# Token columns of the expert tiles: from GpSimd's queue to ScalarE's, one tile on, and a gather loop over tile numbers

## The chip, the cores and the metric

One core of a Trainium2 chip runs the whole program. The metric is the device time of one execution in microseconds (us), as the median of several runs; lower is better.

## The reference, cut to what matters

Three layers over 2304 tokens of width 512: a windowed attention, a top-1 mixture of 8 experts, and a dense feed-forward with a piecewise quadratic. What the change touches is the mixture:

```
e_idx = argmax(x @ w_gate + modality_bias[modality_id], axis=1)
out = zeros((N, D))
for e in range(E):
    mask = e_idx == e
    h = maximum(x[mask] @ w1[e], 0.0)
    out[mask] = gate_w[mask, None] * (h @ w2[e])
```

Each token goes to one expert, so a kernel that computes only what is needed has to sort the tokens by expert, gather their rows, and put the results back in place.

## The kernel before

**Sorting.** The attention writes its tokens to `x_tokens` in DRAM. VectorE (DVE) then works out each token's place, and TensorE turns that into the tile `sorted_tok`: one column per tile of 128 tokens, each holding the token numbers of that tile (L1421). A table `tbl` holds, for each expert, its number of tiles, its first tile number and its first row. VectorE signals `route_done` when the table is complete (L1435).

**The expert stage.** Five engines run loops over the 8 experts and, inside, over an expert's tiles; they meet through semaphores only. In this input 18 tiles are worked on, and they belong to two experts. For tile t:

- GpSimd (POOL) gathers the tile's 128 token rows of 2 KB each from `x_tokens` into the single tile `xt` (`gather_x`, L633). It gathers tiles 0 and 1 ahead of its loop (L636, L638). In the loop it waits for the gather before, copies the column of token numbers to `who` (L651), waits on `xtr_done` until TensorE has transposed the last `xt`, and gathers. Then it stores the column of token numbers to `token_by_row` in DRAM (L659): 128 elements of 4 bytes. Ahead of each such store it waits for the one before to land (`tokrow_st`, L657). For tiles 0 and 1 the loop holds the stores alone, so both stand ahead of the gather of tile 2.
- TensorE (PE) computes the hidden layer of tile t in two halves (`h_part`, L903 to L905, in three passes for float32 precision), transposes the hidden half that ScalarE or VectorE has put into SBUF (L915), transposes the gathered rows of the next tile, t + 1, in `x_transposed(t + 2)` (L888), and then computes the output (`y_part`, L903 to L905 again). The transposes of L888 stand in the middle of the tile, ahead of `y_part`.
- ScalarE (ACT) begins each tile with `y_out(t, row)`: it copies the result of the tile before (VectorE has zeroed the accumulator for t = 0) from PSUM to `y_sb` (L1155), after the earlier store has landed (`y_st`, L1153), and stores 128 rows of 2 KB to `y_sorted` (L1157). Then it applies ReLU to the first hidden half (L1164) and rounds the transposed tiles for the float32 passes. At an expert's first tile it also splits the weights w2 (L1145).
- VectorE computes the low parts that belong to these (L1439, L1449, L1343).
- SyncE (SP) loads the weights: w1 and w2 of the first expert, then those of the next as soon as the first have been split (L455, L460). It then stores the gate values (L500) and loads the columns of the small tiles, `who_s` (L502, 8 transfers of 32 elements).

The result rows lie 128 rows further on in `y_sorted` than in `token_by_row`: the y store of t = 0, which carries zeros, goes to the padding.

**The dense stage.** It works in six groups of 384 rows. SP loads the token numbers (`load_tok`, L476) and the result rows (`load_group`, L479) of a group; POOL gathers the gate values by these numbers (L664) and, later, scatters the finished rows to the output by the same numbers (L694). Group 0 is loaded while the expert stage still runs, once enough rows are stored; group 1 after all y stores have landed (L516). The small tiles of up to 32 tokens per expert are computed in between, and SP stores their columns and results (L495, L497).

Of the kernel before, what the change touches and what calls it, by code (L numbers as in the profile page):

```python
# [31 lines left out]
N = B * S  # L32
DM = H * D
E, F1, F2 = 8, 1024, 2048
# [28 lines left out]
P = 128  # L63
NT = N // P
# [44 lines left out]

def build(nc, q, k, v, mod, w_gate, mod_bias, w1, w2, w_in, w_out, out):  # L110
    x_dram = nc.dram_tensor("x_tokens", [N, DM], f32, kind="Internal").ap()
    tok_dram = nc.dram_tensor("token_by_row", [ROWS, 1], i32, kind="Internal").ap()
# [4 lines left out]
    with ctx:  # L117
# [83 lines left out]
        R = cursor[MASKS]  # L201
# [7 lines left out]
        tbl = at(R, "tbl", [1, 6 * E + 3], i32)  # L209
# [4 lines left out]
        sorted_tok = at(R, "sorted_tok", [P, NC], i32)  # L214
# [99 lines left out]
        tokg_in = [sem("tokg_in0"), sem("tokg_in1")]  # L314
# [74 lines left out]
        def _(sp):  # L389
# [83 lines left out]
                    sp.dma_start(wout_raw[:, ks, :], wov[:, 2 * c:2 * c + 2, :]).then_inc(wo_in[c - KD], 16)  # L473

            def load_tok(g):
                sp.dma_start(tok_g[g % 2], tok_dram[g * TG:(g + 1) * TG, :].rearrange("(j p) d -> p j d", p=P), allow_slow_non_contiguous=True).then_inc(tokg_in[g % 2], 16)  # L476
# [15 lines left out]
            def store_small(n):  # L492
                row = small_row(n)
                sp.wait_ge(sy_ev, n + 1)
                sp.dma_start(tok_dram[bass.ds(row, SR), :], sorted_tok[0:SR, TB + n:TB + n + 1], allow_slow_non_contiguous=True).then_inc(sy_st, 16)  # L495
                for lane in range(SLANES):
                    sp.dma_start(ys_dram[bass.ds(row + P, SR), lane * SD:(lane + 1) * SD], ys[lane * SR:(lane + 1) * SR, :]).then_inc(sy_st, 16)  # L497

            sp.wait_ge(gate_ev, 1)
            sp.dma_start(gate_dram.rearrange("(c p) d -> c (p d)", p=QP), gate_t).then_inc(gate_st, 16)  # L500
            for n in range(E):
                sp.dma_start(who_s[n // SLANES][n % SLANES * SR:(n % SLANES + 1) * SR, :], sorted_tok[0:SR, TB + n:TB + n + 1],  # L502
                             allow_slow_non_contiguous=True).then_inc(who_s_in, 16)
            sp.wait_ge(tokrow_st, 16 * FIRST_ROWS)
            load_tok(0)
            sp.wait_ge(y_st, 16 * FIRST_ROWS + 16)
            load_group(0)
# [6 lines left out]
            for c in range(4, 8):  # L514
                load_wo(c)
            sp.wait_ge(y_st, all_stored)  # L516
            sp.sem_inc(tick, 1)
            for g in range(NG - 2):
                sp.wait_ge(yt_tr, 3 * g + 3)
# [23 lines left out]
        def _(pool):  # L543
# [88 lines left out]
            def gather_x(which):  # L632
                pool.indirect_dma_start(out=xt, out_offset=None, in_=x_dram,  # L633
                                        in_offset=bass.IndirectOffsetOnAxis(ap=which, axis=0)).then_inc(x_in, 16)

            gather_x(sorted_tok[:, 0:1])  # L636
            pool.wait_ge(xtr_done, 2)
            gather_x(sorted_tok[:, 1:2])  # L638
            pool.wait_ge(route_done, 1)
            with pool.Fori(0, E) as e:  # L640
                tiles = pool.value_load(tbl[0:1, bass.ds(e, 1)], min_val=0, max_val=NT)
                first = pool.value_load(tbl[0:1, bass.ds(e + E, 1)], min_val=0, max_val=NT + E - 1)
                off = pool.value_load(tbl[0:1, bass.ds(e + 2 * E, 1)], min_val=0, max_val=N)
                with pool.If(tiles > 0):
                    with pool.Fori(0, tiles) as i:
                        row = nc.s_assert_within(off + i * P, 0, N, skip_runtime_bounds_check_because="a tile starts inside its expert's rows")
                        number = nc.s_assert_within(first + i, 0, TB - 1, skip_runtime_bounds_check_because="there are at most TB tiles")
                        with pool.If(number > 1):
                            pool.wait_ge(x_in, number * 16)
                            pool.sem_inc(tick, 1)  # L650
                            nc.gpsimd.tensor_copy(who, sorted_tok[:, bass.ds(number, 1)]).then_inc(who_in, 1)  # L651
                            pool.wait_ge(who_in, number)
                            pool.wait_ge(xtr_done, number + 1)
                            pool.sem_inc(tick, 1)
                            gather_x(who)
                        with pool.If(number > 0):
                            pool.wait_ge(tokrow_st, number * 16)  # L657
                            pool.sem_inc(tick, 1)
                        pool.dma_start(tok_dram[bass.ds(row, P), :], sorted_tok[:, bass.ds(number, 1)], allow_slow_non_contiguous=True).then_inc(tokrow_st, 16)  # L659
# [395 lines left out]
        def _(act_e):  # L1055
# [59 lines left out]


            act_e.sem_inc(y_st, 16)
            act_e.wait_ge(kt_zero, 4)
            for i in range(4):
                item(0, ("q", i), {("q", i): (i % 2, i, None)})  # L1120
# [30 lines left out]
            def y_out(t, row):  # L1151

                act_e.wait_ge(y_st, t * 16 + 16)  # L1153
                act_e.wait_ge(y_done, t + 1)
                nc.scalar.activation(y_sb, bank[5][:, :], ACT.Copy).then_inc(y_ev, 1)  # L1155
                act_e.wait_ge(y_ev, t + 1)
                act_e.dma_start(ys_dram[bass.ds(row, P), :], y_sb).then_inc(y_st, 16)  # L1157

            def tile(t, row, loaded):

# [104 lines left out]
        def _(dve):  # L1265
# [283 lines left out]
```

## Time and profile before

| | |
|---|---|
| median of 3 runs | 870.35 us (869.32 to 872.0) |
| profiled execution | 864.1 us, of which the span of instructions is 862.5 us |
| granted TensorE clock, mean over the span | 0.968 |
| TensorE busy | 793.4 us (92%) |
| VectorE, ScalarE, GpSimd busy | 359.1 us (42%), 320.9 us (37%), 127.1 us (15%) |

All places in time below are microseconds from the start of the span of the profiled execution. "Releaser" is what ended an engine's wait. A granted clock of 1.00 is TensorE's full 2.4 GHz, 0.50 is 1.2 GHz. "SPq" and "ACTq" rows are the issue of a DMA by that engine; "to landing" counts from the start of the issue until the last part of the transfer has signalled. The expert stage runs from about 163 us to about 394 us, the dense stage from there to the end.

### The profile page before, as it was taken

How to read it: one execution, taken by the hardware profiler on the slowest of the kernel's cores; microseconds unless marked ns; L12 is line 12 of the kernel's file. 1: busy time of each engine (PE TensorE's matmuls, PEld its weight loads, DVE VectorE, ACT ScalarE, POOL GpSimd, SP SyncE). 2: the span in 40 equal slices, each digit the busy share in tenths (PEclk: the TensorE clock that was granted, in tenths of full speed). 3: DMA queues.
4: the chain of work that ended last, by engine and by line, in shares of the span. 5: the costliest groups of instructions: out<-in, count | busy, mean ns of one | idle time of the engine just before them, and what ended most of it. 6: DMA issues, size and time to landing. Idle time of an engine off the chain costs nothing.

```text
span 862.5 us, 15950 instructions
## 1 busy us (share of the span) xinstructions
PE 793.4 (92%) x5987; PEld 674.9 (78%) x5988; DVE 359.1 (42%) x689; ACT 320.9 (37%) x623; POOL 127.1 (15%) x190
## 2 busy tenths in 40 slices
PE   5889993569999999898999999999999999999993
PEld 4668772458888888687888888888888888999993
DVE  2657776621222123424544434343443434354441
ACT  3446551412222223324544433443433334344431
POOL 2452251111111111122100110110011000001001
PEclk9989997689999999999999999999999999999997
DMA  8989832862111112631143433333344233100000
GB/s 178 193 210 239 228 105 65 280 135 49 37 49 37 49 42 80 129 139 37 38 145 123 172 128 99 138 135 104 131 177 159 100 112 124 40 2 37 1 1 36
DMA packets 90040, 92.32 MB, mean 107 GB/s; under 512 B 57924, under 2 KB 63812, under 8 KB 89476
## 3 DMA queue, kind: packets, MB, share of 16 engines
q1 hardware_dynamic: 81332, 71.91, 29.0%
q0 software_dynamic: 5920, 14.70, 5.6%
q10 hardware_dynamic: 2736, 4.98, 1.6%
q8 instruction: 36, 0.59, 0.3%
q14 instruction: 16, 0.13, 0.1%
HBM read 76.61 MB, written 14.96 MB: 106 GB/s over the span
## 4 chain that ended last, share of the span: by engine, by line
PE 82%; DVE 4%; DMA 4%; issue 3%; ACT 3%; SPq 2%; POOL 1%; POOLq 0%; ACTq 0%; DVEq 0%
PE bank L903 21%; PE bank L905 21%; PE bank L904 21%; PE bank L826 2%; PE bank L804 2%; PE bank L986 2%; PE bank L968 2%; PE bank L788 2%; PE bank L915 2%; DMA xt<-x_tokens,who 1%; PE bank L747 1%; DMA kn<-in_k 1%; DMA token_by_row<-sorted_tok 1%; PE bank L998 1%; PE bank L742 1%
## 5 line engine op out<-in xcount | busy, mean ns | idle before, releaser
L1230 ACT ACTIVATE above<-bank,minus 128x384 f32<-128x384 f32 x96 | 55.8, 582 | 175.1 <-DVE ramp L1507 175.1
L1515 DVE TENSOR_TENSOR ramp<-ramp,above 128x384 f32<-128x384 f32 x96 | 53.6, 558 | 103.5 <-ACT ramp L1231 103.5
L1449 DVE TENSOR_TENSOR hT_l<-bank,hT_h 128x512 fp32r<-128x512 f32 x36 | 24.9, 691 | 142.7 <-ACT hT_h L1149 142.7
L1519 DVE TENSOR_TENSOR g_l<-ramp,g_h 128x384 fp32r<-128x384 f32 x96 | 53.6, 558 | 73.0 <-ACT g_h L1251 73.0
L1507 DVE TENSOR_SCALAR ramp<-bank 128x384 f32<-128x384 f32 x96 | 53.4, 556 | 66.1 <-PE bank L905 66.1
L1251 ACT ACTIVATE g_h<-ramp 128x384 fp32r<-128x384 f32 x96 | 50.4, 525 | 72.4 <-DVE ramp L1515 42.0
L903 PE MATMUL bank<-yT_a,win_h 128*128 128x384 f32 x192 | 64.7, 337 | 0.7 <-DVE yT_a L1500 0.7
L694 POOL DMA_INDIRECT out_tokens<-o_sb,tok_g x18 | 17.7, 981 | 321.8 <-ACT o_sb L1258 318.2
L905 PE MATMUL bank<-yT_a,win_l 128*128 128x384 f32 x192 | 64.8, 337 | 0.0
L905 PE MATMUL bank<-yT_b,win_l 128*128 128x384 f32 x192 | 64.8, 337 | 0.0
L903 PE MATMUL bank<-yT_b,win_h 128*128 128x384 f32 x192 | 64.7, 337 | 0.0
L903 PE MATMUL bank<-w_h,xT_h 128*128 128x512 f32 x144 | 58.8, 408 | 6.2 <-DVE w_l L1439 3.5
L904 PE MATMUL bank<-yT_b,win_h 128*128 128x384 f32 x192 | 64.5, 336 | 0.0
L904 PE MATMUL bank<-yT_a,win_h 128*128 128x384 f32 x192 | 64.5, 336 | 0.0
L903 PE MATMUL bank<-w_h,hT_h 128*128 128x512 f32 x144 | 59.9, 416 | 0.6 <-DVE hT_l L1449 0.6
L1231 ACT ACTIVATE ramp<-ramp,half 128x384 f32<-128x384 f32 x96 | 58.2, 606 | 0.0
L903 PE MATMUL bank<-wo_h,g_h 128*128 128x512 f32 x144 | 58.0, 403 | 0.0
L903 PE MATMUL bank<-w_h,g_h 128*128 128x512 f32 x144 | 57.6, 400 | 0.2 <-DVE g_l L1519 0.2
L905 PE MATMUL bank<-w_h,g_l 128*128 128x512 f32 x144 | 56.9, 395 | 0.0
L905 PE MATMUL bank<-w_h,xT_l 128*128 128x512 f32 x144 | 56.8, 395 | 0.0
L904 PE MATMUL bank<-w_l,xT_h 128*128 128x512 f32 x144 | 56.8, 395 | 0.0
L904 PE MATMUL bank<-w_l,g_h 128*128 128x512 f32 x144 | 56.7, 394 | 0.0
(224 smaller groups left out, 1620.0 us busy)
## 6 DMA issues: line engine op xcount, KB each, us to landing
sw<-in_moe_w SPq DMA_DIRECT2D x64, 512.0 KB, 5.6
raw<-in_moe_w SPq DMA_DIRECT2D x16, 512.0 KB, 7.2
y_sorted<-y_sb ACTq DMA_DIRECT2D x19, 256.0 KB, 5.1
qn<-in_q SPq DMA_DIRECT2D x32, 144.0 KB, 2.7
kn<-in_k SPq DMA_DIRECT2D x32, 144.0 KB, 3.0
yraw<-y_sorted SPq DMA_DIRECT2D x6, 768.0 KB, 6.5
win_raw<-in_moe_w_in SPq DMA_DIRECT2D x4, 1024.0 KB, 6.7
vn<-in_v SPq DMA_DIRECT2D x32, 80.0 KB, 3.6
```

The source lines that it names most:

```text
L694: pool.indirect_dma_start(out=out, out_offset=bass.IndirectOffsetOnAxis(ap=tok_g[g % 2][:, j, :], axis=0), in_=o_sb[:, j, :], in_offset=No ...
L788: last[h] = pe.matmul(bank[h][PQ * g:PQ * g + PQ, j * nk:(j + 1) * nk], QT[u % 2][rows, at_:at_ + PQ], KT[u % 2][rows, at_:at_ + nk], star ...
L903: pe.matmul(dst, ah, bh, start=start, stop=False)
L904: pe.matmul(dst, ah, bl, start=False, stop=False)
L905: return pe.matmul(dst, al, bh, start=False, stop=stop)
L1230: nc.scalar.activation(above[f % 2], u_bank[f % 3][:, 0:TG], ACT.Relu, bias=minus1).then_inc(r_done, 1)
L1231: nc.scalar.activation(ramp[f % 2], ramp[f % 2], ACT.Square, bias=half, scale=0.5).then_inc(sq_done, 1)
L1251: nc.scalar.activation(g_h[f % 2], ramp[f % 2], ACT.Copy).then_inc(gh_done, 1)
L1449: nc.vector.tensor_tensor(hT_l[:, cs, :].rearrange("p c t -> p (c t)"), bank[3 + half_][:, :], hT_h[:, cs, :].rearrange("p c t -> p (c t)" ...
L1507: nc.vector.tensor_scalar(ramp[f % 2], u_bank[f % 3][:, 0:TG], -1.0, 1.0, ALU.max, ALU.min).then_inc(c_done, 1)
L1515: nc.vector.tensor_tensor(ramp[f % 2], ramp[f % 2], above[f % 2], ALU.add).then_inc(g_done, 1)
L1519: nc.vector.tensor_tensor(g_l[f % 2], ramp[f % 2], g_h[f % 2].bitcast(f32), ALU.subtract).then_inc(gl_done, 1)
```

## The change

The store of a tile's token column leaves GpSimd's loop and goes to ScalarE's queue, behind the y store, in `y_out`. Since `y_out(t)` handles the result of tile t - 1, `sorted_tok` gets a zero column in front (VectorE, one memset), so that column t is now the column of tile t - 1, and `token_by_row` gets 128 rows of padding in front, so that both stores use the same row. ScalarE waits for the token store before (`tokrow_st`) ahead of each new one. There are now 19 such stores, one with each y store. GpSimd's loop over experts and their tiles, with three table reads per expert, becomes one loop over tile numbers from 2, with one table read ahead of it; its body holds the waits, the copy to `who` and the gather. SP's wait ahead of `load_tok(0)` grows by 16, and a wait for all token stores stands behind that for all y stores.

```diff
-                sp.dma_start(tok_g[g % 2], tok_dram[g * TG:(g + 1) * TG, :]...
+                sp.dma_start(tok_g[g % 2], tok_dram[g * TG + P:(g + 1) * TG + P, :]...
-            sp.wait_ge(tokrow_st, 16 * FIRST_ROWS)
+            sp.wait_ge(tokrow_st, 16 * FIRST_ROWS + 16)
             load_tok(0)
...
             sp.wait_ge(y_st, all_stored)
+            sp.sem_inc(tick, 1)
+            sp.wait_ge(tokrow_st, all_stored)
             sp.sem_inc(tick, 1)
...
-            gather_x(sorted_tok[:, 0:1])
+            gather_x(sorted_tok[:, 1:2])
             pool.wait_ge(xtr_done, 2)
-            gather_x(sorted_tok[:, 1:2])
+            gather_x(sorted_tok[:, 2:3])
             pool.wait_ge(route_done, 1)
-            with pool.Fori(0, E) as e:
-                tiles = pool.value_load(tbl[0:1, bass.ds(e, 1)], min_val=0, max_val=NT)
-                first = pool.value_load(tbl[0:1, bass.ds(e + E, 1)], min_val=0, max_val=NT + E - 1)
-                off = pool.value_load(tbl[0:1, bass.ds(e + 2 * E, 1)], min_val=0, max_val=N)
-                with pool.If(tiles > 0):
-                    with pool.Fori(0, tiles) as i:
...
-                        with pool.If(number > 1):
-                            pool.wait_ge(x_in, number * 16)
-                            pool.sem_inc(tick, 1)
-                            nc.gpsimd.tensor_copy(who, sorted_tok[:, bass.ds(number, 1)]).then_inc(who_in, 1)
-                            pool.wait_ge(who_in, number)
-                            pool.wait_ge(xtr_done, number + 1)
-                            pool.sem_inc(tick, 1)
-                            gather_x(who)
-                        with pool.If(number > 0):
-                            pool.wait_ge(tokrow_st, number * 16)
-                            pool.sem_inc(tick, 1)
-                        pool.dma_start(tok_dram[bass.ds(row, P), :], sorted_tok[:, bass.ds(number, 1)]...).then_inc(tokrow_st, 16)
             n_tiles = pool.value_load(tbl[0:1, 4 * E:4 * E + 1], min_val=NT - 2, max_val=NT + E - 1)
+            with pool.Fori(2, n_tiles) as i:
+                number = nc.s_assert_within(i, 2, TB - 1, ...)
+                pool.wait_ge(x_in, number * 16)
+                pool.sem_inc(tick, 1)
+                nc.gpsimd.tensor_copy(who, sorted_tok[:, bass.ds(number + 1, 1)]).then_inc(who_in, 1)
+                pool.wait_ge(who_in, number)
+                pool.wait_ge(xtr_done, number + 1)
+                pool.sem_inc(tick, 1)
+                gather_x(who)
...
             act_e.sem_inc(y_st, 16)
+            act_e.sem_inc(tokrow_st, 16)
...
                 act_e.wait_ge(y_ev, t + 1)
                 act_e.dma_start(ys_dram[bass.ds(row, P), :], y_sb).then_inc(y_st, 16)
+                act_e.wait_ge(tokrow_st, t * 16 + 16)
+                stored = nc.s_assert_within(t, 0, TB, ...)
+                act_e.dma_start(tok_dram[bass.ds(row, P), :], sorted_tok[:, bass.ds(stored, 1)]...).then_inc(tokrow_st, 16)
...
+            nc.vector.memset(sorted_tok[:, 0:1], 0)
             dve.wait_ge(sort_done, 1)
-            nc.vector.tensor_scalar(sorted_tok, bank[3][:, 0:NC], float(MID), None, ALU.add).then_inc(sorted_ev, 1)
+            nc.vector.tensor_scalar(sorted_tok[:, 1:1 + NC], bank[3][:, 0:NC], float(MID), None, ALU.add).then_inc(sorted_ev, 1)
```

## Rows read from the trace of the kernel before

**Rows 1.** The page's chain that ended last, its lines by share
```profile
PE bank L903 21%; PE bank L905 21%; PE bank L904 21%; PE bank L826 2%; PE bank L804 2%; PE bank L986 2%; PE bank L968 2%; PE bank L788 2%; PE bank L915 2%; DMA xt<-x_tokens,who 1%; PE bank L747 1%; DMA kn<-in_k 1%; DMA token_by_row<-sorted_tok 1%; PE bank L998 1%; PE bank L742 1%
```

**Rows 2.** The chain from 140 to 400 us: start, length, what
```profile
165.38 10.32 DMA token_by_row<-sorted_tok
...
178.34 12.41 DMA xt<-x_tokens,who
190.79 1.12 PE bank L888 x4
```

**Rows 3.** PE's waits, 140 to 400 us: total us, times, longest
```profile
PE bank L888 <- DMA xt<-x_tokens,who: 6.7, 1, 6.7
```

**Rows 4.** PE in order of time: start, length, instruction
```profile
170.52 0.60 PE L888 MATMUL bank<-ident,xt 128*128 128x128 f32 x4
...
183.43 0.39 PE L904 MATMUL bank<-w_l,xT_h 128*128 128x512 f32 x1
183.65 0.40 PE L905 MATMUL bank<-w_h,xT_l 128*128 128x512 f32 x1
...
204.47 0.60 PE L888 MATMUL bank<-ident,xt 128*128 128x128 f32 x4
...
216.74 0.60 PE L888 MATMUL bank<-ident,xt 128*128 128x128 f32 x4
```

**Rows 5.** POOL in order of time: start, length, instruction, idle before it
```profile
159.59 1.10 POOL L633 DMA_INDIRECT xt<-x_tokens,sorted_tok  x1 [3.70 <-PE bank L888]
...
177.24 0.19 POOL L651 COPY who<-sorted_tok 128x1 int32 x1
...
192.73 1.00 POOL L633 DMA_INDIRECT xt<-x_tokens,who  x1 [1.56 <-PE bank L888]
```

**Rows 6.** ACT in order of time: start, length, instruction, idle before it
```profile
179.03 0.34 ACTq L1157 DMA_DIRECT2D y_sorted<-y_sb  x1
...
198.76 0.60 ACT L1155 ACTIVATE y_sb<-bank 128x512 f32<-128x512 f32 x1 [4.19 <-PE bank L905]
199.59 0.35 ACTq L1157 DMA_DIRECT2D y_sorted<-y_sb  x1
201.48 0.60 ACT L1164 ACTIVATE h_sb<-bank 128x512 f32<-128x512 f32 x1 [2.12 <-PE bank L905]
...
408.82 0.58 ACT L1230 ACTIVATE above<-bank,minus 128x384 f32<-128x384 f32 x1 [2.48 <-DVE ramp L1507]
```

**Rows 7.** DMA issues of three short stretches (159, 164 and 179 us): last number us to landing
```profile
xt<-x_tokens,sorted_tok POOLq DMA_INDIRECT x1, 6.8
...
y_sorted<-y_sb ACTq DMA_DIRECT2D x1, 256.0 KB, 5.1
...
y_sorted<-y_sb ACTq DMA_DIRECT2D x1, 256.0 KB, 17.7
```

**Rows 8.** DMA issues of the whole execution: count, KB, median us to landing
```profile
xt<-x_tokens,who POOLq DMA_INDIRECT x16, 3.4
...
token_by_row<-sorted_tok SPq DMA_DIRECT2D x8, 0.1 KB, 1.9
```

**Rows 9.** Landing of token_by_row (first), y_sorted (second), 218 to 345 us
```profile
DMA to landing us min/median/max: 2.6/7.9/10.0
...
DMA to landing us min/median/max: 4.5/5.1/6.8
```

**Rows 10.** Stages: busy PE, PEld, DVE, ACT, POOL, then clock, DMA share, GB/s
```profile
180.00:188.00 8.00, 4.05 (x20) 3.02 (x18) 1.38 (x2) 1.20 (x2) 0.48 (x1) 0.93 0.99 123
...
191.00:194.00 3.00, 3.00 (x13) 2.56 (x12) 0.69 (x1) 0.63 (x2) 1.18 (x2) 0.55 0.01 1
```

**Rows 11.** SP's DMA issues in order of time: start, length
```profile
176.43 1.92 SPq L460 DMA_DIRECT2D raw<-in_moe_w  x4
...
409.86 0.37 SPq L476 DMA_DIRECT2D tok_g<-token_by_row  x1
```

**Rows 12.** DVE in order of time: start, length, instruction, idle before it
```profile
453.32 1.27 DVE L1494 TENSOR_SCALAR yraw<-yraw,gate_g 128x512 f32<-128x512 f32 x3
```

More of the change, by code:

```diff
@@ L111, in build @@
     x_dram = nc.dram_tensor("x_tokens", [N, DM], f32, kind="Internal").ap()
-    tok_dram = nc.dram_tensor("token_by_row", [ROWS, 1], i32, kind="Internal").ap()
+    tok_dram = nc.dram_tensor("token_by_row", [P + ROWS, 1], i32, kind="Internal").ap()
     gate_dram = nc.dram_tensor("gate_by_token", [N, 1], f32, kind="Internal").ap()
@@ L213, in build @@
         who = at(R, "who", [P, 1], i32)
-        sorted_tok = at(R, "sorted_tok", [P, NC], i32)
+        sorted_tok = at(R, "sorted_tok", [P, 1 + NC], i32)
         gate_t = at(R, "gate_t", [NR, QP], f32)
@@ L475, in load_tok @@
             def load_tok(g):
-                sp.dma_start(tok_g[g % 2], tok_dram[g * TG:(g + 1) * TG, :].rearrange("(j p) d -> p j d", p=P), allow_slow_non_contiguous=True).then_inc(tokg_in[g % 2], 16)
+                sp.dma_start(tok_g[g % 2], tok_dram[g * TG + P:(g + 1) * TG + P, :].rearrange("(j p) d -> p j d", p=P), allow_slow_non_contiguous=True).then_inc(tokg_in[g % 2], 16)
             def load_group(g):
@@ L494, in store_small @@
                 sp.wait_ge(sy_ev, n + 1)
-                sp.dma_start(tok_dram[bass.ds(row, SR), :], sorted_tok[0:SR, TB + n:TB + n + 1], allow_slow_non_contiguous=True).then_inc(sy_st, 16)
+                sp.dma_start(tok_dram[bass.ds(row + P, SR), :], sorted_tok[0:SR, 1 + TB + n:2 + TB + n], allow_slow_non_contiguous=True).then_inc(sy_st, 16)
                 for lane in range(SLANES):
@@ L501, in _ @@
             for n in range(E):
-                sp.dma_start(who_s[n // SLANES][n % SLANES * SR:(n % SLANES + 1) * SR, :], sorted_tok[0:SR, TB + n:TB + n + 1],
+                sp.dma_start(who_s[n // SLANES][n % SLANES * SR:(n % SLANES + 1) * SR, :], sorted_tok[0:SR, 1 + TB + n:2 + TB + n],
                              allow_slow_non_contiguous=True).then_inc(who_s_in, 16)
-            sp.wait_ge(tokrow_st, 16 * FIRST_ROWS)
+            sp.wait_ge(tokrow_st, 16 * FIRST_ROWS + 16)
             load_tok(0)
@@ L634, in gather_x @@
                                         in_offset=bass.IndirectOffsetOnAxis(ap=which, axis=0)).then_inc(x_in, 16)
-            gather_x(sorted_tok[:, 0:1])
+            gather_x(sorted_tok[:, 1:2])
             pool.wait_ge(xtr_done, 2)
-            gather_x(sorted_tok[:, 1:2])
+            gather_x(sorted_tok[:, 2:3])
             pool.wait_ge(route_done, 1)
-            with pool.Fori(0, E) as e:
-                tiles = pool.value_load(tbl[0:1, bass.ds(e, 1)], min_val=0, max_val=NT)
-                first = pool.value_load(tbl[0:1, bass.ds(e + E, 1)], min_val=0, max_val=NT + E - 1)
-                off = pool.value_load(tbl[0:1, bass.ds(e + 2 * E, 1)], min_val=0, max_val=N)
-                with pool.If(tiles > 0):
-                    with pool.Fori(0, tiles) as i:
-                        row = nc.s_assert_within(off + i * P, 0, N, skip_runtime_bounds_check_because="a tile starts inside its expert's rows")
-                        number = nc.s_assert_within(first + i, 0, TB - 1, skip_runtime_bounds_check_because="there are at most TB tiles")
-                        with pool.If(number > 1):
-                            pool.wait_ge(x_in, number * 16)
-                            pool.sem_inc(tick, 1)
-                            nc.gpsimd.tensor_copy(who, sorted_tok[:, bass.ds(number, 1)]).then_inc(who_in, 1)
-                            pool.wait_ge(who_in, number)
-                            pool.wait_ge(xtr_done, number + 1)
-                            pool.sem_inc(tick, 1)
-                            gather_x(who)
-                        with pool.If(number > 0):
-                            pool.wait_ge(tokrow_st, number * 16)
-                            pool.sem_inc(tick, 1)
-                        pool.dma_start(tok_dram[bass.ds(row, P), :], sorted_tok[:, bass.ds(number, 1)], allow_slow_non_contiguous=True).then_inc(tokrow_st, 16)
@@ L660, in _ @@
-            n_tiles = pool.value_load(tbl[0:1, 4 * E:4 * E + 1], min_val=NT - 2, max_val=NT + E - 1)
+            n_tiles = pool.value_load(tbl[0:1, 4 * E:4 * E + 1], min_val=NT - 2, max_val=NT + E - 1)
+            with pool.Fori(2, n_tiles) as i:
+                number = nc.s_assert_within(i, 2, TB - 1, skip_runtime_bounds_check_because="there are at most TB tiles")
+                pool.wait_ge(x_in, number * 16)
[5 more added lines that the diff above has]
+                gather_x(who)
@@ L1157, in y_out @@
                 act_e.dma_start(ys_dram[bass.ds(row, P), :], y_sb).then_inc(y_st, 16)
+                act_e.wait_ge(tokrow_st, t * 16 + 16)
+                stored = nc.s_assert_within(t, 0, TB, skip_runtime_bounds_check_because="there are at most TB tiles")
+                act_e.dma_start(tok_dram[bass.ds(row, P), :], sorted_tok[:, bass.ds(stored, 1)], allow_slow_non_contiguous=True).then_inc(tokrow_st, 16)
             def tile(t, row, loaded):
```

## The prediction

> **What bounds the kernel now.** I read the page's chain that ended last first. Most of it is matmuls: three lines of TensorE carry 21% each [rows 1]. So the end is set by TensorE nearly everywhere, and removing POOL or ACT time as such buys nothing. But two pieces of 1% each stand among them, and both are what the change touches: the store of a token column and the gather of `xt`.
>
> The chain of the expert stage says where they are. The store of tile 0's column (10.32 us from 165.38) is followed by the gather of tile 2 (12.41 us from 178.34), and that by TensorE's transposes at 190.79 [rows 2]. The table of waits gives TensorE one wait for this gather, 6.7 us long [rows 3]. After it the tiles follow each other at a fixed step, from 204.47 to 216.74, that is 12.27 us [rows 4]; no other tile's gather appears among TensorE's waits for `who`. So the loss is one event at the beginning of the stage and not a toll per tile.
>
> Why is that gather late? POOL issues the gather of tile 1 at 159.59 [rows 5]. Then come the table reads (nothing else stands between that gather's end at 160.69 and 165.38), the store of tile 0's column, its landing at 165.38 + 10.32 = 175.70, the store of tile 1's column, and only then the copy to `who` at 177.24 and the gather at 178.34 [rows 2, 5]. The buffer `xt` had been free since TensorE's transposes at 170.52 [rows 4]. POOL waited for a landing that no one else needed.
>
> **The part that pays: the gather of tile 2.** In the new loop POOL has, between the gathers of tiles 1 and 2, one table read, a wait for the first of them, the copy of 0.19 us and the wait for TensorE. The gather of tile 1 landed 6.8 us after 159.59, at 166.4 [rows 5, 7]. So POOL is ready by about 167 and then waits for the transposes, that start at 170.52 and take 0.60 us modelled, or about 0.44 by the chain's steps. I put the gather at 171.1, which is 7.2 us earlier than now. It lands after 3.4 us (median of its kind) to 12.4 us (the slow one itself) [rows 2, 8]: between 174.5 and 183.5.
>
> It is needed when the hidden layer of tile 1 ends. The last of its matmuls starts at 183.65; matmuls here start 0.22 to 0.23 us apart, so the next instruction could start at 183.88 [rows 4]. Even the slowest landing is ahead of that. So the wait goes: 190.79 - 183.88 = 6.91 us.
>
> A second sum comes with it. From the late transposes at 190.79 to the next at 204.47 TensorE took 13.68 us, against the 12.27 of a tile in step [rows 2, 4], so 1.41 us more. The stage from 191 to 194 was granted a clock of 0.55, mostly the lower of the two levels, 1.2 GHz, right after 7 us without work [rows 10]; 3 us at 0.55 is a loss of 3 x 0.45 = 1.35 us, which is that 1.41 within rounding. With no idle time there I expect the clock to stay at 2.4 GHz. Together: 204.47 - (183.88 + 12.27) = 8.32 us.
>
> Everything behind this point is paced by TensorE, and the weights of the second expert are loaded a hundred microseconds ahead of their use. So I let the 8.32 us pass through to the end.
>
> **What ScalarE gets.** Per tile: a wait, a few register instructions and a DMA issue. Two issues of this queue took 0.34 and 0.35 us [rows 6]; with the registers I take 0.45, bounded below by 0.34 and above by what would still fit. In a tile in step the y store's issue ends at 199.94 and ReLU starts at 201.48, having waited for TensorE [rows 6]. So 1.5 us are free there, 1.1 after the new issue. The cover would be gone from 1.5 us on, and each 0.5 us beyond it would cost about 15 x 0.5 = 7.5 us over the tiles in step. The last `y_out` has 2.48 us of idle time behind it, 0.34 of it the y store's issue [rows 6]; that fits also. I cost this at nothing.
>
> **What the new wait on ScalarE can cost.** Queued behind it are ReLU of the first hidden half, both roundings and the w2 split; TensorE waits for the transposes that need ReLU. The store of a column has to land before `y_out` comes again: 12.27 us, plus the 1.1 just counted, plus about 0.5 that ReLU's result waits for TensorE, so 13.9 us from its issue. The trace of before does not show a 512-byte store of 128 elements on ScalarE's queue. Its bounds: SP's store of 32 such elements lands in 1.9 us [rows 8], POOL's of 128 in 2.6 to 10.0 with a median of 7.9 [rows 9]. Below nothing it cannot be. In line behind the y store (4.5 to 6.8 us [rows 9]) the sum is at worst 16.8 minus 0.5 between the issues, 16.3; at the medians 7.9 + 5.1 - 0.5 = 12.5. I take 8, as the nearest row, POOL's, moves the same elements: hidden.
>
> **The y store of tile 0, which comes early now.** `y_out(2)` copies after the y store issued at 179.03 has landed. That one took 17.7 us, although the one at 164 took 5.1 [rows 6, 7]. Today this is hidden, since `y_out(2)` starts at 198.76. It will want to start at 198.76 - 8.32 = 190.44, with about 1.6 us before TensorE feels it, so at 192.0 at the latest: 13.0 us from the issue. What made it slow? From 180 to 188 the DMA engines were busy at 0.99 but moved only 123 GB/s [rows 10], with SP's 2 MB of w2 issued from 176.43 ahead of it [rows 11] and POOL's store of tile 1's column, issued at 176.58, landing through that stretch. With the change that column store is issued after the y store, at about 179.8, and can no longer slow what is in front of it. I expect it to land within 5.1 us, the row at 164, to some 10 us, my estimate for 256 KB behind what is left of w2 at full rate; hence hidden.
>
> The Trainium skill speaks against the hope that a change of issuer helps as such: "DMA: Bandwidth & Descriptors", section "Issuing engines are not separate DMA queues", says that all issuers share the same 16 DMA engines, and that another issuer saves only its own issue time. By that rule alone the sum would be the 0.56 us of POOL issues that nobody waits for, thus nothing. What the trace shows there is a wait in program order, and I keep to the trace.
>
> **The next gather.** The gather of tile 3 moves from 192.73 [rows 5] to about 184.5, into the end of w2, the column store of tile 1 and the `who_s` loads. It is needed at 183.88 + 12.27 = 196.15, 11.6 us later. At 3.4 it is early; at the 12.4 of the slow one TensorE waits 0.8 us and perhaps loses the 1.4 of the clock again. I take nothing, and keep 2.2 as a bound.
>
> **Small things.** VectorE's memset of one column stands ahead of its wait for TensorE's sorting matmuls; uncovered it would cost about 0.2, as the nearest row of one column, POOL's copy of 0.19 [rows 5]. SP's `load_tok(0)` now comes with `load_group(0)`, still tens of microseconds before POOL needs it. The new wait of SP delays `load_tok(1)`, now at 409.86 [rows 11], by the column store's landing, up to 10 us; its data is first used after a gate gather, at 453.32 [rows 12]. POOL's own 18 stores and its loads per expert vanish from an engine that otherwise waits for TensorE.
>
> **The rivals.**
> - A, the forecast: wait and low clock gone, nothing takes their place. 8.3 us.
> - B, the gather of tile 3 is late instead. 8.3 - 2.2 = 6.1 us. For it: a slow stretch of 8 us in the DMA engines. Against it: no other 2 MB load starts then.
> - C, the y store still takes 17.7 us. ScalarE is held until 196.7; TensorE waits 196.7 - 192.0 = 4.7 us and loses 1.4 of clock. 8.3 - 6.1 = 2.2 us remain. For it: the measured 17.7, if it is w2 and not the column store that slows it. It decides from 13.0 us on.
> - D, no gain: the gather of tile 2 is as late as now because the DMA engines, not POOL's order, set it. It would have to take 19.7 us from 171.1, more than any gather here.
>   The rule quoted above from the Trainium skill's "DMA: Bandwidth & Descriptors" points to this one.
> - E, slower: the column store on ScalarE's queue lands later than 13.9 us after its issue in every tile. At 16.3 us that is 2.4 x 15 = 36 us lost against 8.3 gained, net 28. It turns the sign at 13.9 + 8.3/15 = 14.5 us. For it: elements of 4 bytes are slow on POOL, and they queue behind 256 KB. Against it: SP's 1.9 us, and the medians' 12.5.
>
> **How the numbers follow.** The profiled execution took 864.1 us for a span of 862.5, and the median of the runs is 870.35, 0.7% above it; nothing in the trace says where that difference lies. I assume the same event there and subtract the same amount. A: 864.1 - 8.3 = 855.8 for a profile, 870.35 - 8.3 = 862.0 for the median. B 864.2, C 868.1, D 870.4, E 898. Chances: A 0.72, B 0.08, C 0.09, D 0.04, E 0.07. A and B make 0.80; with the runs' own scatter of about 1.5 us, which also covers a gain somewhat over 8.3, the range is 859.5 to 866.5. Bound of what can be told from no change: 0.3%, 2.6 us, so 867.7. A and B are faster, C lies on the border and I halve it: faster 0.84, same 0.09, slower 0.07.
>
> **What would show it.** Right: the gather of tile 2 starts near 171, TensorE's waits lose the line for `who`, L888 follows at 12.27 us from 183.9 on, the clock stays at 1.00 through 191 to 194, and the new store's issue lies between the y store's and ReLU, with ReLU still released by TensorE 2.1 us after `y_sb`'s copy. Wrong: a wait of ReLU or `y_sb` for a DMA near 191 (C), a gather landing after 196 (B), ScalarE waiting for `token_by_row` in every tile and L888 at more than 12.27 us (E).

## The result, and the profile after

The change made the kernel faster by more than forecast: 858.37 us median (855.84 to 861.0, 4 runs) against 871.17 us (869.32 to 872.97, 4 runs), a ratio of 0.985 with a 95% interval of 0.982 to 0.989. That is 12.8 us where 862.0, a gain of 8.3 us, was forecast, and it lies outside the range of 859.5 to 866.5. The profiled execution took 858.0 us for a span of 855.9; by the forecast it was 855.8 for the execution. Profile against profile the gain is only 6.1 us. An execution takes 1.6 us more than its span in the kernel before and 2.1 us in the changed one, in every profile; why is not known. So two questions are open: did the mechanism work as said, and where does the rest come from?

The page's chain comes first, as in [rows 1]; line numbers have moved by 9 or less.

```profile
PE bank L894 22%; PE bank L896 22%; PE bank L895 22%; SPq L397 4%; SPq L410 2%; PE bank L977 2%; PE bank L959 2%; PE bank L906 2%; SPq L403 1%; SPq L404 1%; PE bank L989 1%; SPq L408 1%; PE bank L879 1%; DMA kn<-in_k 1%; DVE w_l L1435 0%
```

The two DMA pieces of [rows 1] are gone. TensorE's waits from 140 to 400 us (total, times, longest) have no line for the gather `who` any more, where [rows 3] had 6.7 us; the three longest are:

```profile
PE bank L886 <- DVE by_lo L1412: 11.9, 2, 10.7
PE bank L879 <- DMA xt<-x_tokens,sorted_tok: 3.8, 1, 3.8
PE bank L894 <- DVE w_l L1435: 3.5, 1, 3.5
```

GpSimd in order of time, against [rows 5] (this execution runs 2.0 us later from its first transposes on, 160.23 against 158.20):

```profile
161.62 0.98 POOL L635 DMA_INDIRECT xt<-x_tokens,sorted_tok  x1 [3.89 <-PE bank L879]
169.24 0.18 POOL L647 COPY who<-sorted_tok 128x1 int32 x1 [6.64 <-DMA xt<-x_tokens,sorted_tok]
173.61 1.07 POOL L635 DMA_INDIRECT xt<-x_tokens,who  x1 [4.19 <-PE bank L879]
182.95 0.18 POOL L647 COPY who<-sorted_tok 128x1 int32 x1 [8.27 <-DMA xt<-x_tokens,who]
186.97 0.98 POOL L635 DMA_INDIRECT xt<-x_tokens,who  x1 [3.84 <-PE bank L879]
```

And TensorE's transposes, tile by tile, against [rows 4]:

```profile
172.22 0.60 PE L879 MATMUL bank<-ident,xt 128*128 128x128 f32 x4
...
185.58 0.60 PE L879 MATMUL bank<-ident,xt 128*128 128x128 f32 x4
...
197.86 0.60 PE L879 MATMUL bank<-ident,xt 128*128 128x128 f32 x4
```

The transposes that stand in tile 0, 1 and 2 are called those of tile 0, 1 and 2 here. The gather of tile 2 starts 1.4 us after the transposes of tile 0 (before: 7.8 us) and has landed 9.1 us later, ahead of its use. From tile 0's transposes to tile 2's are 197.86 - 172.22 = 25.64 us, against 204.47 - 170.52 = 33.95 before. That is 8.31 us, the forecast 8.32. The clock did not fall either (length, busy PE, PEld, DVE, ACT, POOL, clock, DMA share, GB/s), against 0.55 in [rows 10]:

```profile
184.00:191.00 7.00, 7.00 (x38) 5.86 (x37) 2.77 (x4) 1.80 (x3) 0.98 (x1) 1.00 1.04 222
191.00:204.00 13.00, 13.00 (x65) 10.76 (x64) 2.77 (x4) 2.99 (x5) 1.16 (x2) 1.00 0.42 48
```

ScalarE carries the column store without loss, even where its issue is slow. Against [rows 6]:

```profile
192.14 0.60 ACT L1147 ACTIVATE y_sb<-bank 128x512 f32<-128x512 f32 x1 [4.19 <-PE bank L896]
192.97 0.35 ACTq L1149 DMA_DIRECT2D y_sorted<-y_sb  x1
193.51 1.29 ACTq L1152 DMA_DIRECT2D token_by_row<-sorted_tok  x1
194.86 0.60 ACT L1159 ACTIVATE h_sb<-bank 128x512 f32<-128x512 f32 x1 [2.12 <-PE bank L896]
```

The issue of the column store took 1.29 us here and 0.66 one tile earlier, in heavy DMA traffic, and 0.34 to 0.41 in the later tiles but for two near the end (1.05 and 1.32). ReLU still waited for TensorE, not for the store: 0.06 us were left in this tile. The landing of all DMAs that touch `token_by_row`, 200 to 345 us:

```profile
DMA to landing us min/median/max: 4.1/7.0/9.8
```

The 4.1 is not a store: it is SyncE's load of `tok_g`, which reads the same tensor. The column stores alone took 6.6 to 9.8 us here, and the largest of all, issued at 181.26, took 12.0. That is short of the 13.9 us at which a store would have held ScalarE.

One thing this first profile does not show. The y store of tile 0's result, issued at 180.72, landed in 6.9 us here, but in 10.9 to 12.3 us in the other four profiles of the changed kernel (experiment 2). In three of them `y_out(2)` does wait for it, the sign of rival C, as in the fourth (below it ReLU):

```profile
192.54 0.60 ACT L1147 ACTIVATE y_sb<-bank 128x512 f32<-128x512 f32 x1 [5.20 <-DMA y_sorted<-y_sb]
...
194.30 0.60 ACT L1159 ACTIVATE h_sb<-bank 128x512 f32<-128x512 f32 x1 [1.16 <-PE bank L896]
```

ScalarE is then about 1 us late, which the 2.12 us of idle time before ReLU absorb: TensorE's step over this tile is 12.28 us there too. So the early stage pays what was forecast, with less room on ScalarE. The rest must lie in other places, or in the kernel before.

### The profile page after: what moved, and what is told of

It reads as the page before. It is cut to its first block, busy times and chain, and to the rows that moved or that the text cites. A ratio compares the mean times of both kernels' runs of the same rounds, so it can differ in the third digit from the quotient of the medians.

```text
span 855.9 us, 15723 instructions
## 1 busy us (share of the span) xinstructions
PE 796.3 (93%) x5987; PEld 676.9 (79%) x5988; DVE 359.6 (42%) x690; ACT 321.3 (38%) x623; POOL 116.6 (14%) x171
## 4 chain that ended last, share of the span: by engine, by line
PE 75%; SPq 11%; DVE 5%; issue 4%; ACT 2%; DMA 1%; ACTq 0%; POOL 0%; DVEq 0%
PE bank L894 22%; PE bank L896 22%; PE bank L895 22%; SPq L397 4%; SPq L410 2%; PE bank L977 2%; PE bank L959 2%; PE bank L906 2%; SPq L403 1%; SPq L404 1%; PE bank L989 1%; SPq L408 1%; PE bank L879 1%; DMA kn<-in_k 1%; DVE w_l L1435 0%
```

## The experiments

Every kernel was timed against the kernel before on its own chip. Seven of them are one of the two kernels unchanged, with a profile of its own, since a gain read from one pair of profiles turned out to be the weak point.

**1. The kernel before, three times more.** No edit.

> The kernel before, unchanged, taken once more with a profile. It measures how far two sets of runs of one program stand apart, and how typical the first profile of it was (864.1 us, against 869.3 to 873.0 in the timed runs). Theory 1 (the wait for the gather of tile 2 is the whole gain, and in most runs it is longer than the 6.9 us of the first profile): a profile of 868 to 873 us shows TensorE's wait for the gather of tile 2 at 10 to 15 us. Theory 2 (the gain has a second part elsewhere): the wait is again 6 to 8 us in a profile of 868 to 873 us, and another stretch is longer. Theory 3 (runs scatter by the attention stage, and the 12.8 us are partly chance): the profile lies anywhere between 864 and 873 us and the difference sits before 150 us.

870.29 us median, ratio 1.0007 (0.998 to 1.0034). Profile 868.99 us, wait for the gather 6.9 us, so not the 10 to 15 of theory 1. Of the 4.9 us that its span is longer than in the first profile, 0.6 lie between the transposes of tiles 0 and 2, and 3.3 ahead of them.

> The kernel before once more, for a third profile. So far two profiles show the stretch from the transposes of L888 in tile 0 to those in tile 3 at 33.95 and 34.59 us, against 25.65 us in the changed kernel. If the wait for the gather of tile 2 varies and explains the timed runs that are slower than the profiles, it is above 36 us in one of them; if not, it is again 34 to 35 us and the rest of a difference stands elsewhere.

872.67 us, ratio 1.0046 (1.0015 to 1.0078), although nothing differs; so differences of half a per cent between two comparisons mean nothing here. Its profile took 875.77 us and shows the long form of the wait. TensorE's wait in the stage:

```profile
PE bank L888 <- DMA xt<-x_tokens,who: 11.3, 1, 11.3
```

GpSimd's gather and copy, and TensorE's transposes, in order of time:

```profile
182.30 1.00 POOL L633 DMA_INDIRECT xt<-x_tokens,who  x1 [0.91 <-POOL who L651]
189.87 0.55 POOL L659 DMA_DIRECT2D token_by_row<-sorted_tok  x1 [6.56 <-DMA token_by_row<-sorted_tok]
199.96 0.18 POOL L651 COPY who<-sorted_tok 128x1 int32 x1 [9.55 <-DMA xt<-x_tokens,who]
```

```profile
174.91 0.60 PE L888 MATMUL bank<-ident,xt 128*128 128x128 f32 x4
...
199.77 1.12 PE L888 MATMUL bank<-ident,xt 128*128 128x128 f32 x4 [11.34 <-DMA xt<-x_tokens,who]
```

The issue is where it was, 7.4 us behind the transposes of tile 0, but the landing takes 17.4 us instead of 12.4. Two of its stages (columns as above):

```profile
183.00:190.00 7.00, 5.44 (x26) 4.15 (x25) 1.39 (x2) 1.35 (x3) 0.44 (x2) 1.00 1.10 51
...
200.00:204.00 4.00, 4.00 (x14) 3.41 (x14) 1.01 (x2) 1.19 (x2) 1.72 (x3) 0.50 0.13 24
```

While tile 1's column store lands, the DMA engines are busy throughout and move 51 GB/s, against 123 in [rows 10]. The clock costs more too: 1.2 GHz for all of 200 to 204, and 14.89 us to the next transposes where a tile in step takes 12.28, so 2.6 us against the 1.4 of the first profile. This loss does not simply follow the length of the wait (experiment 3: 2.9 us behind a wait of 4.9).

> The kernel before, for a fourth profile. The stretch from L888 in tile 0 to tile 3 was 33.95, 34.59 and 39.75 us in the first three. If it really varies with the landing of one gather, it lies between 33.5 and 41 us, and the whole time moves with it one for one, plus 1 to 2 us for the clock.

868.38 us, ratio 0.9985 (0.9945 to 1.0026); wait 6.2 us, profile 866.67 us. The stretch from tile 0's transposes to tile 2's is thus 33.95, 34.59, 39.75 and 33.66 us in four profiles of one program: mean 35.5, median 34.3. The mean rests on one long wait in four.

**2. The changed kernel, four times more.** No edit.

> The changed kernel, unchanged, taken once more. All theories: no wait of TensorE for the gather of tile 2. Theories 1 and 2: again about 12 to 13 us faster than the kernel before. Theory 3: nearer to 8.3 us faster, ratio about 0.990.

857.2 us, ratio 0.9873 (0.983 to 0.9915).

> The changed kernel once more, for a third profile. All theories: that stretch at 25.6 to 25.7 us, GpSimd's last drain at 6.6 us, and the wait at the change of expert again longer than before by about 1.5 us with the clock at the lower level behind it.

860.56 us (2 runs), ratio 0.9894 (0.9832 to 0.9956).

> The changed kernel once more, as the control for the run beside it and for the wait behind the last kernel with more stores on GpSimd: median 857 to 860 us. L888 steps from tile 0 to tile 3 25.6 us, drain 6.6 us.

859.79 us, ratio 0.9876 (0.9824 to 0.9928).

> The changed kernel as the control on the same chip: 857 to 861 us, drain 6.61 us, 25.6 us from L888 in tile 0 to tile 3.

858.51 us, ratio 0.9851 (0.9815 to 0.9888). In all five profiles the stretch is 25.64 us within 0.01. So the gain of this stretch is 8.0 to 14.1 us, by which execution of the kernel before one takes, 9.85 us by the mean and 8.6 by the median.

**3. The gather of tile 2 late again, in the changed kernel.**

```diff
+            pool.wait_ge(x_in, 32)
+            nc.gpsimd.tensor_copy(who, sorted_tok[:, 3:4]).then_inc(who_in, 1)
+            pool.wait_ge(who_in, 2)
+            pool.wait_ge(xtr_done, 3)
+            pool.wait_ge(y_ev, 2)
+            gather_x(who)
-            with pool.Fori(2, n_tiles) as i:
+            with pool.Fori(3, n_tiles) as i:
...
```

> The changed kernel, with only the gather of tile 2 held back until ScalarE has copied the result of tile 0 (about 8 us later, where the kernel before had it). Theory 1: the whole gain goes, to within 2 us of the kernel before if the gather lands as late as there; if it lands in some 6 us, TensorE waits about 1 to 4 us and 2 to 5 us of the gain go. Theory 2: at least the second part, about 4.5 us, stays in any case. Rival from the prediction (the order on POOL does not matter, the DMA engines set it): no change against the changed kernel.

866.54 us, ratio 0.9965 (0.9928 to 1.0002); the changed kernel beside it had 857.2. So one late gather takes 9.3 of the 12.3 us back. GpSimd's gather, then TensorE's transposes:

```profile
181.34 0.98 POOL L635 DMA_INDIRECT xt<-x_tokens,who  x1 [13.92 <-ACT y_sb L1153]
```

```profile
190.71 1.12 PE L885 MATMUL bank<-ident,xt 128*128 128x128 f32 x4 [4.88 <-DMA xt<-x_tokens,who]
```

It was issued 9.0 us behind tile 0's transposes and landed in 9.3 us; the stretch is 33.55 us. I had expected 2 to 5 us for a landing of some 6, and the whole gain for one as late as in the kernel before (12.4); it landed between the two, the wait was 4.9, and the clock behind it took 2.9 more (15.13 us for a tile of 12.28). In the profile that is 7.9 us of stretch, in the timed runs 9.3. The rival that the order on GpSimd does not matter is refuted.

**4. w2 of the second expert later.** SP waits two tiles before it loads these 2 MB; nothing else is touched, in the kernel before and in the changed one.

```diff
                     sp.wait_ge(w2_lo, split)
                     sp.sem_inc(tick, 1)
+                    with sp.If(act > 0):
+                        sp.wait_ge(xtr_done, 6)
+                        sp.sem_inc(tick, 1)
```

> The kernel before, with only the second expert's w2 (2 MB) loaded two tiles later, once tile 3's rows have been transposed twice over, so that it does not meet the gather of tile 2; POOL's order and its column stores are untouched. Theory 5 (the gather of tile 2 is issued late because of POOL's order, 7 us, and lands late because w2's traffic and the column store share the engines with it): it is issued where it was, but lands within 4 to 6 us, so TensorE's wait shrinks from 6.9 to 11.3 us to under 1.5, and most of the gain of the change, 7 to 10 us, comes without the change. Rival (the column store of tile 1 on POOL's own queue holds the gather, w2 has no part): the landing stays at 10 to 12 us and the kernel within 2 us of before.

864.46 us, ratio 0.9896 (0.9845 to 0.9947). Of the stage, GpSimd's gather, TensorE's wait, and the DMA rate:

```profile
184.54 1.01 POOL L636 DMA_INDIRECT xt<-x_tokens,who  x1 [0.91 <-POOL who L654]
```

```profile
PE bank L891 <- DMA xt<-x_tokens,who: 2.3, 1, 2.3
```

```profile
184.00:193.00 9.00, 7.39 (x35) 5.76 (x33) 1.38 (x2) 1.79 (x3) 1.56 (x2) 1.00 0.47 43
```

More than half of the change's gain (6.9 of 11.5 us beside it) comes with GpSimd's order and stores left alone. The landing is 9.1 us, not the 4 to 6 expected, with hardly any other traffic, but behind the column store in the same queue. The four profiles of the kernel before have 11.7 to 17.4 there, so by this one profile w2 adds about 3 to 8 us, and behind the column store the gather takes 9 even without it. With neither ahead of it, some 4 us before w2 and 5 before a column store, the gather of tile 2 in experiments 5 and 6 landed in 3.4 and 3.5 us. ScalarE's y store, issued at 186.36 here, still took 13.9 us, against 16.5 to 18.6 with w2.

> The changed kernel with w2 of the second expert late as well. Theory 5: no wait is left to remove, so the same as the changed kernel within 1 us, but the gather of tile 3 lands in under 6 us instead of 8. If some of the changed kernel's slower runs come from that gather meeting w2, its runs lie closer together.

861.97 us, ratio 0.9868 (0.9814 to 0.9922), beside 859.79 for the changed kernel: the gather of tile 3 lands earlier (within 5.3 us), nothing is gained and the runs do not lie closer together (855.2 to 866.2, beside 857.0 to 866.0). So that gather meeting w2 is not what scatters the changed kernel's runs.

**5. The order on GpSimd alone, with the stores left on its queue.** In the loop over experts each gather now stands two tiles ahead of its column store:

```diff
+            gather_tile(2)
...
                         with pool.If(number > 0):
+                            with pool.If(n_tiles > number + 2):
+                                gather_tile(ahead)
                             pool.wait_ge(tokrow_st, number * 16)
                             pool.sem_inc(tick, 1)
                         pool.dma_start(tok_dram[bass.ds(row, P), :], sorted_tok[:, bass.ds(number, 1)]...
```

> The kernel before, with the column stores left on POOL's queue and in its loop over experts, but each gather issued two tiles ahead of its column store instead of behind the store of the tile before. Theory 1: the same time as the changed kernel (ratio to the kernel before 0.984 to 0.989), for the order on POOL is all that matters. Theory 2 (moving the stores off POOL's queue gives a part of its own): 4 us or so slower than the changed kernel.

870.68 us, ratio 1.0012 (0.9982 to 1.0043), where I had expected the changed kernel's time. The early stretch is repaired (13.35 and 12.28 us, as in the changed kernel), but the column stores now lag behind the gathers, and the last two stand in front of the gather of the first small tiles:

```profile
PE bank L894 <- DMA xt<-x_tokens,who_s: 6.2, 1, 6.2
```

```profile
374.43 0.56 POOL L666 DMA_DIRECT2D token_by_row<-sorted_tok  x1 [7.93 <-DMA token_by_row<-sorted_tok]
382.35 0.54 POOL L666 DMA_DIRECT2D token_by_row<-sorted_tok  x1 [7.36 <-DMA token_by_row<-sorted_tok]
390.75 1.00 POOL L679 DMA_INDIRECT xt<-x_tokens,who_s  x1 [7.86 <-issue]
```

**6. The same, and that gather ahead of the last two stores** (the `who_s[0]` gather moved into the loop at `number == n_tiles - 2`).

> As order_only (column stores on GpSimd's queue, each gather two tiles ahead of its store), and the gather of the first small tiles ahead of the last two column stores as well, which took 6.2 us of wait in order_only. Theory 1 with theory 4: no wait of TensorE for a gather, and 1.5 us slower than the changed kernel for the longer drain, so about 859 us. If the queue of the column stores itself matters: slower than 861 us.

868.81 us, ratio 0.9996 (0.9967 to 1.0025), where about 859 was expected. The wait moves on once more, to the gate gathers and the scaling that follow on GpSimd:

```profile
PE bank L1014 <- POOL yraw L697: 10.3, 1, 10.3
```

In neither of the two orders tried was there a place in GpSimd's program where a landing of 7 to 8 us per column could be waited for at no cost. On ScalarE's queue the next wait for it comes 12.3 us later, when it has landed.

**7. GpSimd's last drain.** From the first instruction of the dense stage on ScalarE (at 408.82 us in the kernel before, [rows 6]) to the end, the seven profiled executions so far with the column stores on GpSimd need 453.64 to 453.69 us, and the seven without 452.18 to 452.24. The difference is one piece: behind the last scatter of the output stands a DRAIN of GpSimd, 8.080 us long in every profile with the column stores on GpSimd, 6.615 us in every profile without. A DRAIN counts as no engine's busy time and stands in no row; what the rows show is the gap from the last scatter's end to the end of the span, 862.5 - 852.34 = 10.16 us before and 855.9 - 847.19 = 8.71 after:

```profile
851.37 0.97 POOL L694 DMA_INDIRECT out_tokens<-o_sb,tok_g  x1 [0.30 <-issue]
```

```profile
846.22 0.97 POOL L685 DMA_INDIRECT out_tokens<-o_sb,tok_g  x1 [0.30 <-issue]
```

Three kernels change the number of GpSimd's DMAs and nothing of the expert stage. First 18 more column stores, to a spare tensor, four or five per group, while GpSimd is idle:

```diff
+                if 1 <= g <= 4:
+                    for n in range((0, 4, 8, 13)[g - 1], (4, 8, 13, 18)[g - 1]):
+                        if n:
+                            pool.wait_ge(spare_st, 16 * n)
+                        pool.dma_start(spare_dram[n * P:(n + 1) * P, :], sorted_tok[:, n + 1:n + 2]...).then_inc(spare_st, 16)
+                    pool.wait_ge(spare_st, 16 * (4, 8, 13, 18)[g - 1])
```

> The changed kernel, with 18 column stores of 128 elements more on GpSimd's queue, to a spare tensor, four or five in each of the groups 1 to 4 of the dense stage, where GpSimd waits for some 60 us. In both kernels GpSimd ends with a drain: 8.08 us long before, 6.61 us after. Theory 4 (the drain grows with the number of DMAs that GpSimd has issued, and the 18 stores that left its queue are 1.47 us of the gain): the drain is 8.08 us again, and the kernel 1.5 us slower than the changed one. Rival (the drain depends on something else of the loop): 6.61 us and no difference.

Drain 8.080 us. 863.12 us, ratio 0.9943 (0.9909 to 0.9976), 2.6 us above the changed kernel beside it (of which there are only two runs) where 1.5 was expected; its runs lie between 858.2 and 870.3 us. Its profile took 858.16, with 0.5 us lost in group 3 beside the drain.

Then the same with 16 elements in place of 128 (`sorted_tok[0:16, ...]`):

> The changed kernel with 18 more stores on GpSimd's queue, as more_pool, but of 16 elements each instead of 128. Theory 4a (per DMA): the drain is 8.08 us again. Theory 4b (per packet or element): between 6.61 and 8.08, nearer to 6.8 if it goes by elements. The time is 0 to 1.5 us above the changed kernel.

Drain 8.080 us again, with 5920 packets on GpSimd's queue in both. 861.45 us, ratio 0.9885 (0.9845 to 0.9926), beside 858.51 for the changed kernel: 2.9 us, where up to 1.5 was expected.

Last, 24 DMAs fewer: SyncE issues the stores of the attention's tokens.

```diff
-                pool.dma_start(xb[0:whole, 0:DM // 2]...).then_inc(xo_st[0], 16)
-                pool.dma_start(xb[whole:S, 0:DM // 2], ...).then_inc(xo_st[0], 16)
...
-                        pool.dma_start(xd[c, r], ...).then_inc(xo_st[1], 16)
+                    if u == 1:
+                        sp.wait_ge(o_ev, done_p)
+                        store_p(prev)
+                    if u == 3:
+                        sp.wait_ge(o_ev, done_d)
+                        store_d(prev)
```

> The changed kernel, with the 24 stores of the attention's tokens to x_tokens (144 to 512 KB each) issued by SyncE instead of GpSimd, behind the same waits. Theory 4a (the drain costs 81 ns per DMA that GpSimd issued): the drain is 6.61 - 24 x 0.0814 = 4.66 us and the kernel up to 2 us faster than the changed one, if the attention stage does not lose by SyncE's loads waiting behind the stores. Theory 4b (it goes by the packets of its queue, 2.5 ns each): a different figure, by the packets that leave the queue. If the drain is not touched: 6.61.

Drain 4.655 us, where 4.66 was expected per DMA; by packets (1728 fewer, at the 2.5 ns each that 1.465 us for 576 packets gives) I estimate 2.2. With 98, 80 and 56 DMAs issued by GpSimd the drains are 8.080, 6.615 and 4.655 us: 0.0815 us for each and 0.1. But 859.98 us, ratio 0.9866 (0.9829 to 0.9904), is no gain over 858.51: its expert stage starts at 166.7 us instead of 157.7 to 161.5 (some of that may be scatter, as two kernels of experiment 4 started at 164), with a lower clock in the attention (1.00 in the changed kernel for the same 40 us):

```profile
80.00:120.00 40.00, 35.99 (x538) 29.10 (x538) 23.31 (x54) 19.54 (x50) 13.86 (x16) 0.83 0.88 194
```

No version beat the changed kernel.

**The account.** Means over four profiles of the kernel before and five of the changed one, in us:

| stretch | before | changed | gain |
|---|---|---|---|
| start to first transposes of `xt` | 160.6 (158.2 to 162.3) | 159.4 (157.7 to 161.5) | 1.2 |
| to those of tile 0 | 12.6 | 12.6 | 0.0 |
| tile 0 to tile 2 | 35.5 (33.7 to 39.8) | 25.64 | 9.85 |
| change of expert | 15.7 (15.3 to 16.8) | 16.9 (16.7 to 16.9) | -1.2 |
| GpSimd's drain | 8.08 | 6.615 | 1.47 |
| span | 867.3 | 856.1 | 11.2 |
| execution less span | 1.6 | 2.1 | -0.5 |

The first row is scatter of the attention, which the change does not touch; the other kernels here start at 158.5 to 166.7. The change of expert is a loss that I did not expect: TensorE waits as long as before, but comes back at the lower clock. Before, then after, at that place:

```profile
348.70 0.49 PE L903 MATMUL bank<-w_h,xT_h 128*128 128x512 f32 x1 [2.77 <-issue]
349.03 0.39 PE L904 MATMUL bank<-w_l,xT_h 128*128 128x512 f32 x1
```

```profile
342.18 0.79 PE L894 MATMUL bank<-w_h,xT_h 128*128 128x512 f32 x1 [2.74 <-issue]
342.77 0.63 PE L895 MATMUL bank<-w_l,xT_h 128*128 128x512 f32 x1
```

One of the four profiles of the kernel before has it too (16.83 us), so it can come without the change; but the other three are the only ones without it, as the five of the changed kernel and the eight of the other versions all have it (16.7 to 16.9). Why it comes or not is left open.

## Why the prediction was wrong

- **What bounds the kernel, and the part that pays.** Right. The gather starts right behind the transposes of tile 0, TensorE's wait and the low clock there are gone, and against the same profile the stretch shortens by 8.31 us, forecast 8.32.
- **The size of that term.** Here the forecast failed. It took the 6.91 us of wait and 1.41 us of clock from one execution and subtracted them from the median of others ("I assume the same event there and subtract the same amount"). The event varies: 6.2 to 11.3 us of wait in four profiles, 33.7 to 39.8 us for the stretch. The gain that was forecast as 8.32 is 8.0, 8.3 and 8.9 us by three of them and 14.1 by the fourth, a mean of 9.85. The 6 us between that profile and the median, which the prediction named and could not place, were a warning that executions of this program differ, and not a measure of the event: the third profile's span is 11.7 us longer than the first's, half of it (5.8) in this stretch, the second's 4.9 longer with 0.6 of it here.
- **A term put at nothing.** GpSimd's drain is shorter by 81 ns for each of the 18 DMAs it no longer issues: 1.47 us of the span, shown by three kernels. The prediction had valued GpSimd's stores at nothing, because they "vanish from an engine that otherwise waits for TensorE"; the end of the kernel waits for GpSimd. Outside the span 0.5 us are lost again, which the prediction did not have either.
- **"I let the 8.32 us pass through".** Not all of it arrived: by the mean 1.2 us are lost to the clock at the change of expert, though it is not shown that the change causes this.
- **What ScalarE gets, and the new wait.** Right at no cost, but with less room than thought: I took 0.45 us for the wait, the registers and the issue, with 1.5 free, and issues took up to 1.32 us in the first profile and 1.65 in one tile of the third, where ReLU began 0.3 us later and TensorE's step stayed at 12.27. The landing was 6.6 to 9.8 us in step, I had taken 8. The 2.6 us that the prediction gives as the least for GpSimd's stores [rows 9] is SyncE's load of `tok_g`; the least store there took 7.1.
- **The y store (rival C).** The time of 5.1 to 10 us was too short in four of five profiles: 6.9, 12.1, 10.9, 12.3 and 12.3 us, against 13.0 of cover. That rival C cost nothing was close, and partly luck: ScalarE waited in three of them, TensorE in none. In the kernel before it took 16.5 to 18.6 us, and 13.9 with w2 moved away, so w2 alone had not made it slow.
- **The next gather (rival B).** It took 6.7 to 8.2 us in five profiles and was early enough in all.
- **Rivals D and E** did not come. D was that the DMA engines, not the order on GpSimd, set the gather; late_gather refutes it. The rule of the Trainium skill, "DMA: Bandwidth & Descriptors", section "Issuing engines are not separate DMA queues", that another issuer saves only its own issue time, pointed to it. These runs differ from that sum of nothing by 9.5 to 12.8 us: what moved with the stores were their waits in GpSimd's program order. Experiments 5 and 6, where the stores stay on GpSimd and the time stays at 869 to 871, show the same from the other side.

9.85 + 1.47 - 1.2 is 10.1 us of the 11.2 between the mean spans; less the 0.5 outside the span, 9.6 us of an execution (with the median of the stretch in place of the mean, 8.4). The timed comparisons give 9.5 to 12.8, so some 3 to 4 us of the first one's 12.8 are not accounted for. Long waits may be more frequent in the timed runs than in four profiles, or the attention scattered in favour of the changed kernel; neither is shown. Nor is it shown why two kernels with 18 more DMAs on GpSimd lose 2.6 and 2.9 us where their profiles lose 1.5 to 2 of the span.

## What to carry to other kernels

A wait for a DMA landing costs what stands behind it in that engine's program order: put it where the next visit comes later than the landing, and gathers that feed the critical engine ahead of stores nobody needs yet. A stall that ends with a DMA in heavy traffic has a distribution: take it from several profiles, and when the profiled execution is well under the median of the runs, widen the term that varies rather than subtract it as it stands. Count GpSimd's DMAs too, since the end of the span pays for each. And look for a rival's sign in more than one profile: here it was absent from the first and present in three others.

## What the runs showed of the hardware

- GpSimd's DRAIN at the end of the program: 0.1 + 0.0815 us for each DMA it issued (98, 80 and 56 of them: 8.080, 6.615, 4.655 us); 18 stores of 16 elements add as much as 18 of 128.
- A store of 128 elements of 4 bytes to consecutive DRAM words takes 6.6 to 12.1 us to land from ScalarE's queue in the four profiles of the changed kernel that have its landing, and 6.8 to 12.8 from GpSimd's in the four of the kernel before. While one landed beside w2 in the kernel before, the DMA engines were busy throughout and moved 123 and 51 GB/s (180 to 188 us of the first profile, 183 to 190 of the third); at 184 to 187 us of the changed kernel w2 ran at 402 GB/s. Which of the transfers under way holds the engines is not shown.
- A gather of 128 rows in step takes longer in the changed kernel, 5.1 to 5.4 us in the median of a profile against 3.4 before; it costs nothing there.
- An idle time of TensorE of 2.7 to 2.8 us at the same place of the program was followed by the full clock in three profiles of the kernel before, and by the lower one in its fourth and in all five of the changed kernel.
